# Attention and MLP kernel: the two heads' sums folded by one matmul, their inverses spread by two transposes

## What was changed

Before, two accumulating matmuls of 14 columns put head 0's sums into rows 0 to 63 and head 1's into rows 64 to 127, and one transpose of 128 partitions brought the inverses to their rows. After, one matmul of 28 columns puts both heads' sums into all 128 rows; the addition and the reciprocal take 28 columns instead of 14, and two transposes of 64 partitions each pick the columns of their head. The 0/1 matrix has 128 columns instead of 192 and is built by seven selections of 128 columns instead of five of 64; inv grows from 14 to 28 columns.

```diff
@@ -99,7 +99,7 @@
         p = [sb(f"p{j}", [128, 2, S]) for j in range(PROBS)]
         tile_sum = sb("tile_sum", [128, NQ, 2 * BLOCKS])
         part_sum = sb("part_sum", [128, 2 * BLOCKS])
-        inv = sb("inv", [128, BLOCKS])
+        inv = sb("inv", [128, 2 * BLOCKS])
         inv_rows = sb("inv_rows", [128, S])
         x_ring = sb("x_ring", [128, DC, RING])
         x_hi = [sb(f"x_hi{j}", [128, DC * TT], F32R) for j in range(2)]
@@ -115,7 +115,7 @@
         lnt_hi = sb("lnt_hi", [128, FC, TT], F32R)
         lnt_lo = sb("lnt_lo", [128, FC, TT], F32R)
         ident = sb("ident", [128, 128])
-        fold = sb("fold", [128, 3 * D])
+        fold = sb("fold", [128, 128])
         cap_sb = sb("cap_sb", [128, 8])
         gain_sb = sb("gain_sb", [128, FC])
         minus_half = sb("minus_half", [128, 1])
@@ -374,10 +374,10 @@
             pool.wait_ge(ident_step, 1)
             pool.affine_select(out=ident[:, :], in_=ident[:, :], compare_op=ALU.not_equal, fill=1.0, base=0,
                                pattern=[[-1, 128]], channel_multiplier=1).then_inc(ident_step, 1)
-            for d in range(-1, 4):
-                pool.wait_ge(fold_set, 2 + d)
-                pool.affine_select(out=fold[:, D:2 * D], in_=fold[:, D:2 * D], compare_op=ALU.not_equal, fill=1.0,
-                                   base=-32 * d, pattern=[[-1, D]], channel_multiplier=1).then_inc(fold_set, 1)
+            for d in range(-3, 4):
+                pool.wait_ge(fold_set, 4 + d)
+                pool.affine_select(out=fold[:, :], in_=fold[:, :], compare_op=ALU.not_equal, fill=1.0,
+                                   base=-32 * d, pattern=[[-1, 128]], channel_multiplier=1).then_inc(fold_set, 1)
             for slot in range(GROUPS):
                 if slot + 1 in ROUND[1:TAIL]:
                     split_x(ROUND.index(slot + 1), slot)
@@ -536,12 +536,15 @@
 
             def invert(n):
                 dve.wait_ge(fold_done, n + 1)
-                dve.tensor_scalar(inv[:, :], pv_ps[:, S:S + BLOCKS], sum_eps, None, ALU.add).then_inc(inv_step, 1)
-                dve.wait_ge(inv_step, 3 * n + 1)
+                dve.tensor_scalar(inv[:, :], pv_ps[:, S:S + 2 * BLOCKS], sum_eps, None, ALU.add).then_inc(inv_step, 1)
+                dve.wait_ge(inv_step, 4 * n + 1)
                 dve.reciprocal(inv[:, :], inv[:, :]).then_inc(inv_step, 1)
-                dve.wait_ge(inv_step, 3 * n + 2)
-                dve.transpose(inv_rows[:, :].rearrange("p (b j) -> p b j", j=32),
-                              inv[:, :].unsqueeze(2).broadcast_to([128, BLOCKS, 32])).then_inc(inv_step, 1)
+                dve.wait_ge(inv_step, 4 * n + 2)
+                for e in range(2):
+                    rows = slice(e * D, (e + 1) * D)
+                    dve.transpose(inv_rows[rows, :].rearrange("p (b j) -> p b j", j=32),
+                                  inv[rows, e * BLOCKS:(e + 1) * BLOCKS].unsqueeze(2).broadcast_to([D, BLOCKS, 32])
+                                  ).then_inc(inv_step, 1)
 
             def scale_x(n):
                 dve.wait_ge(pv_done, n + 1)
@@ -552,7 +555,7 @@
                     dve.wait_ge(x_split, 3)
                 if n == 3 * PAIRS_PER_BATCH:
                     dve.wait_ge(x_split, 6)
-                dve.wait_ge(inv_step, 3 * n + 3)
+                dve.wait_ge(inv_step, 4 * n + 4)
                 dve.tensor_tensor(x_pair(n), pv_ps[:, 0:S], inv_rows[:, :], ALU.mult).then_inc(x_ready, 1)
 
             def split_win(i):
@@ -700,11 +703,8 @@
             def fold_sums(n):
                 pe.wait_ge(part_ready, n + 1)
                 if n == 0:
-                    pe.wait_ge(fold_set, 6)
-                dst = pv_ps[:, S:S + BLOCKS]
-                pe.matmul(dst, fold[:, D:3 * D], part_sum[:, 0:BLOCKS], start=True, stop=False)
-                pe.matmul(dst, fold[:, 0:2 * D], part_sum[:, BLOCKS:2 * BLOCKS], start=False,
-                          stop=True).then_inc(fold_done, 1)
+                    pe.wait_ge(fold_set, 8)
+                pe.matmul(pv_ps[:, S:S + 2 * BLOCKS], fold[:, :], part_sum[:, :], start=True, stop=True).then_inc(fold_done, 1)
 
             def mlp_in(t, n, chunks):
                 hi, lo = x_halves(t)
```

## The program it belongs to

```python
scores = scale * np.matmul(q, k.transpose(0, 1, 3, 2))      # 4 x 12 heads, 448 x 448
scores = cap * np.tanh(scores / cap)
scores = scores - np.max(scores, axis=-1, keepdims=True)
attn = np.exp(scores)
attn = attn / (np.sum(attn, axis=-1, keepdims=True) + 1e-09)
x = np.matmul(attn, v)                                       # rows: tokens, 768 columns
h = x @ w_in                                                 # 768 -> 1024
solu = h * softmax(h)
ln = (solu - mean(solu)) / np.sqrt(var(solu) + 1e-06) * g_ln
out = ln @ w_out                                             # 1024 -> 768
```

## Where the time went without the edit

| What | Before |
|---|---|
| median of three runs | 462.29 us (459.39 to 462.73) |
| profiled execution, its time / its span | 458.13 us / 456.3 us |
| TensorE matmul busy | 427.0 us, 94% of the span |
| VectorE busy | 272.8 us, 60% |
| ScalarE busy | 258.5 us, 57% |
| GpSimd busy | 178.3 us, 39% |
| mean granted TensorE clock | 0.992 |
| share of the chain that ended last | PE 80%, DVE 7%, ACT 4%, POOL 4% |

### Profiler output for the unedited kernel

How to read it: one execution, slowest core, us unless ns; L and a number is a source line. 1 busy time by engine, 2 the same in 40 slices (tenths; PEclk the granted TensorE clock), 3 DMA queues, 4 the chain that set the end, 5 groups by cost and what they waited for, 6 DMA issues and landing times.

```text
span 456.3 us, 5993 instructions
## 1 busy us (share of the span) xinstructions
PE 427.0 (94%) x2152; PEld 318.4 (70%) x2152; DVE 272.8 (60%) x425; ACT 258.5 (57%) x296; POOL 178.3 (39%) x206
## 2 busy tenths in 40 slices
PE   5788885997999999999999988999999999999997
PEld 1233343665776768787787868678778778889997
DVE  6879887868655855655556564474575541454440
ACT  5978886678765675466554644576466532122211
POOL 2065851861682662551725508048061003220000
PEclk9999999899999999999999998999999999999999
DMA  7845441342443222221322302322210000000001
GB/s 238 231 129 161 144 141 55 95 153 59 119 118 103 78 89 71 80 88 30 116 60 79 98 22 77 100 71 90 77 38 18 0 36 35 2 0 37 17 36 52
DMA packets 25758, 36.97 MB, mean 81 GB/s; under 512 B 4224, under 2 KB 23936, under 8 KB 25728
## 3 DMA queue, kind: packets, MB, share of 16 engines
q1 hardware_dynamic: 25728, 36.59, 26.2%
HBM read 31.07 MB, written 5.51 MB: 80 GB/s over the span
## 4 chain that ended last, share of the span: by engine, by line
PE 80%; DVE 7%; ACT 4%; POOL 4%; issue 3%; DMA 1%; SPq 0%; POOLq 0%; DVEq 0%; ACTq 0%
PE pv_ps L696 15%; PE h_ps L726 8%; PE h_ps L728 7%; PE h_ps L727 7%; PE out_ps L760 7%; PE out_ps L761 6%; PE out_ps L762 6%; PE s_ps L684 6%; PE s_ps L685 6%; PE s_ps L740 3%; ACT p L417 3%; DVE inv_rows L543 1%; DVE x_ring L556 1%; PE pv_ps L762 1%; PE pv_ps L761 1%
## 5 line engine op out<-in xcount | busy, mean ns | idle before, releaser
L417 ACT ACTIVATE p<-s_ps,cap_sb 112x896 f32<-112x896 f32 x96 | 96.4, 1005 | 88.9 <-PE s_ps L685 76.9
L527 DVE TRANSPOSE_TENSOR_REDUCE tile_sum<-p 128x28 f32<-128x896 f32 x96 | 105.7, 1105 | 49.4 <-ACT p L423 49.2
L423 ACT ACTIVATE p<-p,cap_sb 112x896 f32<-112x896 f32 x96 | 109.1, 1137 | 3.0
L696 PE MATMUL pv_ps<-p,v 112*64 112x448 f32 x384 | 78.6, 552 | 0.0
L726 PE MATMUL h_ps<-win_hi,x_lo 128*128 128x512 f32 x144 | 59.8, 415 | 9.9 <-POOL x_lo L364 9.4
L760 PE MATMUL out_ps<-wout_hi,lnt_lo 128*128 128x384 f32 x176 | 61.9, 351 | 2.9 <-ACT out_rows L462 2.9
L684 PE MATMUL s_ps<-q_mix,k_lo 128*112 128x448 f32 x144 | 53.9, 375 | 7.1 <-ACT p L417 7.1
L761 PE MATMUL out_ps<-wout_lo,lnt_hi 128*128 128x384 f32 x176 | 60.0, 341 | 0.0
L762 PE MATMUL out_ps<-wout_hi,lnt_hi 128*128 128x384 f32 x176 | 60.0, 341 | 0.0
L728 PE MATMUL h_ps<-win_hi,x_hi 128*128 128x512 f32 x144 | 56.5, 392 | 0.0
L727 PE MATMUL h_ps<-win_lo,x_hi 128*128 128x512 f32 x144 | 56.4, 391 | 0.0
(11 more groups left out here) (93 smaller groups left out, 621.1 us busy)
## 6 DMA issues: line engine op xcount, KB each, us to landing
q_raw<-qT SPq DMA_DIRECT2D x72, 112.0 KB, 2.6
k_raw<-kT SPq DMA_DIRECT2D x72, 112.0 KB, 2.7
v<-vP SPq DMA_DIRECT2D x48, 112.0 KB, 2.3
out<-out_rows SPq DMA_DIRECT2D x28, 192.0 KB, 1.9
solu<-w_in SPq DMA_DIRECT2D x6, 512.0 KB, 3.5
out_rows<-w_out SPq DMA_DIRECT2D x8, 384.0 KB, 3.8
x_ring<-qT SPq DMA_DIRECT2D x6, 224.0 KB, 3.5
x_ring<-kT SPq DMA_DIRECT2D x6, 224.0 KB, 3.6
```

The lines of the kernel that those rows point to most:

```text
L417: act.activation(p[group % PROBS][0:QT, :, :], score_bank(group)[0:QT, :, 0:S], ACT.Tanh, scale=cap_sb[0:QT, 3:4]).then_inc(tanh_done, 1)
L423: act.activation(rows, rows, ACT.Exp, bias=cap_sb[0:QT, 4:5], scale=cap_sb[0:QT, 1:2]).then_inc(exp_done, 1)
L527: dve.tensor_reduce(tile_sum[:, g, :], p[group % PROBS][:, :, :].rearrange("p e (b j) -> p (e b) j", j=32), AX.X, ALU.add, apply_transpose ...
L696: last = pe.matmul(pv_ps[e * D:(e + 1) * D, 0:S], v[n % 2][:, e, g, :], probs[0:QT, e, :], start=(g == 0), stop=(g == NQ - 1))
```

## Forecast, written ahead of the run

The prediction took the loop through each pair's inverse sums to set the pace until about 80 us, then TensorE. Its terms, +4.8 - 1 - 4 + 1 + 0.4 = +1.2 us, led to 463.5 us, range 459.8 to 467.5.

## Timing with the edit

Run time went up by 1.6%.

| What | Before | After |
|---|---|---|
| median of four runs each | 462.51 us (459.39 to 464.31) | 469.58 us (468.74 to 470.54) |
| ratio after to before | | 1.0161, 95% interval 1.0100 to 1.0222 |
| profiled execution: time / span | 458.13 / 456.3 us | 468.74 / 467.0 us |
| TensorE busy / rest of the span | 427.0 / 29.3 us | 429.6 / 37.4 us |
| VectorE busy | 272.8 us | 290.1 us |

The kernel became 1.6% slower, about 7 us, where 463.5 us (459.8 to 467.5) had been forecast. TensorE has 48 matmul records fewer, and yet its busy time is 2.6 us longer and its idle time 8.1 us longer. The two profiled executions lie 10.6 us apart, more than the medians, since the one of before ran at a higher clock than its other runs (0.992; 19 later ones had 0.974 to 0.989).

A forecast was written before the change was run, and what follows sets the result against it.

The forecast's parts named there:

- the halves have no discount: VectorE's second transpose: half the partitions were expected to save no time, so each pair pays about 0.66 us more, 16 us in all.
- the early path: First stage, fold through inverse and transpose to x's scaling: seven pairs up to 72 us add 4.8 us, less 1 us.
- the sum: Whole kernel: early delay, shorter folds, TensorE's gain and later transposes added as +4.8 - 1 - 4 + 1 + 0.4 = +1.2 us.
- the relief on TensorE: One of two folding matmuls goes: 0.25 us per pair, about 4 us over some 16 pairs where TensorE is the limit.
- the later transposes: Chain meeting the transpose at 103, 160 and 273 us, 1 us together, and at 378.5 us, a net 0.4 us.
- an exposed first stage and a sheltered rest: The added VectorE time delays the chain in the first stage; later most of it hides behind TensorE's work.
- The other side that was feared: Slack before the weight preparation swallows the early delay, TensorE's 4 us gain stays, and the time is about 459 us.

## Looking back

### Why the prediction was wrong

The main cause is the second transpose on VectorE. The new kernel with one transpose in the place of the two, which leaves out the choice of the second head's columns, took 458.05 us instead of 469.58 us, and the old kernel with its transpose cut into two halves became 2.5% slower.

The transpose costs time in two ways. To tell them apart, matmuls whose result nobody reads were added in TensorE's waits, in the old and in the new kernel; in these filled kernels the mean granted clock was 0.995 to 1.0. They took 455.02 and 459.31 us, so 4.3 us of the loss are the delay itself, net of the shorter fold, and the rest is TensorE's clock.

- **Right: the halves have no discount.** The forecast took 0.66 us for the second transpose, arguing only from another engine's 64-partition operations. Each half took 642 ns, where the whole had taken 645 ns.
- **Right in size, in part by luck: the early path.** The forecast counted seven transposes in the chain up to 72 us, 4.8 us, less 1 us for shorter folds, 3.8 us net. In the filled kernels the scaling of pair 5, the sixth, starts 4.1 us later (76.31 against 72.24 us). But the chain before holds six transposes up to 72 us and not seven; the next one stands at 102.71 us (start us, us, what):

```profile
20.16 0.66 DVE inv_rows L543
...
30.33 0.66 DVE inv_rows L543
...
40.91 0.66 DVE inv_rows L543
...
51.16 0.66 DVE inv_rows L543
...
61.65 0.66 DVE inv_rows L543
...
71.64 0.66 DVE inv_rows L543
...
102.71 0.66 DVE inv_rows L543
```

Six make 4.0 us. Left out were the operations of 28 columns: the reciprocal went from 241 to 328 ns and the addition from 231 to 247 ns, 0.6 us over six pairs. A transpose too many and an omission nearly cancelled.
- **Wrong: the sum has no term for TensorE's clock.** The forecast treated every later TensorE duration as fixed. The chain became longer just where TensorE waits for it, and the granted clock was at 1.2 GHz for longer: 24 us in the profiled execution, 7 us before. The mean clock was 0.970 with two transposes and 0.985 with one in their place. With the added matmuls the new kernel fell from 469.58 to 459.31 us and the old one from 460.76 to 455.02 us. That leaves 4.3 us for the delay, and 2.8 us of the 7.1 us loss for the clock (4.5 us by the old kernel's later median of 460.76 us). Without the clock's share, 4.3 us on 462.51 us would have given about 466.8 us, inside the range. This was the largest single miss, and the one that put the time outside.
- **Wrong in size: the relief on TensorE.** The forecast gave 0.25 us per pair back, 4 us over 16 pairs. The fold did become 0.22 us shorter by its loads, but it isn't given back in full at every pair: in the kernel with the new fold and one transpose the scaling of pair 23 was 2.64 us ahead of before, that of pair 8 0.34 us, so 15 pairs gave 2.3 us, 0.15 us per pair.
- **Too low: what the later transposes cost.** The forecast charged 1.4 us for those behind the first batch. In the filled kernels the lead of the old one grows from 4.1 us at pair 5 to 6.1 us at pair 8, and then again by 0.5, 0.8 and 0.3 us at pairs 12, 18 and 21. About 1.2 us of that is one stretch at the lower clock that the profiled execution of the filled new kernel still had near 80 us (an estimate: 3.4 us, at the 0.36 us for each that the slope below gives; that execution took 460.46 us, against a median of 459.31 us); 2.3 us are left. Between these steps the lead falls by 2.2 us, which is the relief again.
- **The sum at a full clock.** So it was about 4.1 + 2.3 - 2.2 = 4.2 us, where the forecast had 3.8 + 1.4 - 4 = 1.2 us; most of these 3 us lie in the relief.
- **Where the time arose.** The second transpose in pairs 0 to 7 alone gave 466.34 us, in pairs 8 to 23 alone 461.31 us, against 458.05 us with it in none: 8.3 and 3.3 us, 1.0 us for an early pair and 0.2 us for a late one (9.3 and 2.4 us by the ratios to the kernel before). The forecast's picture of an exposed first stage and a sheltered rest was right. That an early pair pays more than the 0.67 us of its transpose fits the clock; with the clock held up this split wasn't measured.
- **The other side that was feared** was an early delay swallowed by slack, with 459 us. The slack isn't there: TensorE's wait for GpSimd's split ahead of the input layer grew, as these lines of the costliest groups show, first before and then after (behind the second bar: idle us ahead of the group, and its releaser).

```profile
L726 PE MATMUL h_ps<-win_hi,x_lo 128*128 128x512 f32 x144 | 59.8, 415 | 9.9 <-POOL x_lo L364 9.4
L760 PE MATMUL out_ps<-wout_hi,lnt_lo 128*128 128x384 f32 x176 | 61.9, 351 | 2.9 <-ACT out_rows L462 2.9
L684 PE MATMUL s_ps<-q_mix,k_lo 128*112 128x448 f32 x144 | 53.9, 375 | 7.1 <-ACT p L417 7.1
```

```profile
L726 PE MATMUL h_ps<-win_hi,x_lo 128*128 128x512 f32 x144 | 59.9, 416 | 13.6 <-POOL x_lo L364 12.9
L760 PE MATMUL out_ps<-wout_hi,lnt_lo 128*128 128x384 f32 x176 | 62.8, 357 | 4.6 <-ACT out_rows L462 4.6
L687 PE MATMUL s_ps<-q_mix,k_lo 128*112 128x448 f32 x144 | 54.5, 379 | 9.1 <-ACT p L417 9.0
```

These three waits of TensorE grew by 3.7, 1.7 and 2.0 us, 7.4 us in all, of the 8.1 us that its idle time grew.

What stays open: the profiled execution of the new kernel also ran at the lower clock from about 14 us, ahead of its first fold at 20.04 us, so that stretch can't come from the fold or the transposes. From 8 to 22 us the clock was 0.88 there, but also in the one-transpose kernel's profiled execution, which took only 455.48 us, and 1.00 in before's; which of the other runs had it isn't known. Nor is it shown what makes the slow stretch around 80 us longer in the new kernel, since the wait of 3.38 us ahead of it is as long in both. The added matmuls also occupy TensorE, so 4.3 us is the difference at a full clock with them in place, not a bound to the last tenth.

### What to carry to other kernels

Before an operation is moved to an engine with idle time, look for it in the chain stage by stage: here 0.67 us on a 60%-busy VectorE cost about 1.0 us in an early pair, whose result TensorE waits for, and 0.2 us in a late one. Splitting the transpose by partitions doubled its cost here, from 645 ns to two times 642 ns, so time an operation on fewer partitions before splitting it, and look for another place for the selection (none was tried here). And where TensorE idles for a few microseconds at a time, price a longer wait together with the slower matmuls behind it.

### What the runs showed of the hardware

- **The spread of one and the same kernel follows the clock.** In 19 runs of the kernel before, five at a mean clock of 0.989 averaged 459.5 us and five at 0.981 averaged 462.1 us: about 3.3 us for each 0.01. Carried on to a clock of 1.0, the first mean gives 459.5 - 3.6 = 455.9 us, where the kernel with added matmuls in TensorE's waits took 455.02 us. For after, 469.58 us at a mean of 0.970 gives about 459.6 us, where the filled one took 459.31 us. By this estimate most of what the added matmuls give comes through the clock.
- **The price of the lower level.** From 0.989 to 0.981 it is 7.3 us more at 1.2 GHz (2 x 0.008 x 459), and they cost 2.7 us, 0.36 us for each. The Trainium skill, page "TensorE: Matmul & The Clock Gate", section "HAM oscillation — how this bites in real kernels", counts a throttled microsecond as half a microsecond lost; the runs here show less. That TensorE isn't what ends all of that time would explain it, but isn't shown.
- **Useless work made the old kernel faster.** The added matmuls took the kernel before from 460.76 to 455.02 us, ratio 0.9859 (0.9826 to 0.9893). The same page of the Trainium skill, section "What's actually happening", says that the lower clock is the default and activity releases it; the granted clock of 0.999 to 1.0 in these runs agrees.
- **The reciprocal grows with its columns more than the addition does:** from 14 to 28 columns, the two widths measured, it went from 241 to 328 ns, the addition that reads the fold's result from 231 to 247 ns.
